# Expert items of a fused attention, experts and MLP kernel: h turned by VectorE and moved through DRAM, down products an item later, weights loaded by GpSimd

## The edit

TensorE no longer transposes h. VectorE turns it in 32x32 blocks from PSUM into SBUF (`turn_h`), SyncE writes it to a DRAM buffer (`write_h`, 512 KB) and reads it back with the blocks moved to the other partition quarters (`read_h`, four transfers of 128 KB); ScalarE's relu writes the result into the PSUM banks that the transposes used. The contraction rows of x, w1 and w2 are dealt to partitions as `(p k)`, so that a weight matrix is one transfer with one contiguous piece per partition. Down products come two items behind the up products instead of one. SyncE loads the rows of x, GpSimd the weights and wfold; wfold is loaded and split after the expert weights instead of at the start. The diff, without the semaphore declarations, the first expert's load and some moved lines:

```diff
@@ -50,6 +50,7 @@
...
+    h_d = nc.dram_tensor("h_turned", [2 * P, F], fp32).ap()
     wfold_d = nc.dram_tensor("wfold_rows", [NJ * P, DM], fp32).ap()
     ctx = ExitStack()
...
@@ -221,17 +222,20 @@
...
         f_ht = [tensor_at(f"f_ht_{y}", half_at + 2 * DM + y * F, F, fp32r).rearrange("p (j t) -> p j t", j=FC) for y in range(2)]
-        f_h = cols(take(F), F)
+        take(F)
         f_in = cols(take(FR * XW), FR * XW).rearrange("p (r w) -> p r w", r=FR)
         align()
         x2_at = take(8 * XW)
         x2 = cols(x2_at, 8 * DM).rearrange("p (b g w) -> p b g w", b=2, w=QW)
-        assert 8 * DM >= NJ * DM
-        wfold_sb = tensor_at("wfold", x2_at, NJ * DM, fp32).rearrange("p (i c) -> p i c", c=DM)
+        wfold_sb = tensor_at("wfold", stage_at, NJ * DM, fp32).rearrange("p (i c) -> p i c", c=DM)
         align()
         x2t_at = take(2 * KC * BANK)
         x2t = [tensor_at(f"x2t_{y}", x2t_at + y * KC * BANK, KC * BANK, fp32r).rearrange("p (k t) -> p k t", k=KC) for y in range(2)]
         wh_at = take(2 * NJ * DM)
+        HR = 3
+        hb = [cols(wh_at + i * F, F) for i in range(2)]
+        hr = [cols(wh_at + (2 + i) * F, F) for i in range(HR)]
+        assert (2 + HR) * F <= 2 * NJ * DM and F == NQ * 2 * P
         xb = [cols(turn_at, DM), cols(row_sel_at, DM), cols(take(DM), DM)]
         ids_f = cols(take(2 * NT), 2 * NT).rearrange("p (t w) -> p t w", w=2)
         m3_early, m3t_early, mo_early, fo_at = fold_place(fold_at, EARLY)
...
@@ -455,7 +453,8 @@
...
-        X2_ITEM = 14
+        X2_ITEM = 18
+        LAG = 2
         assert ready_item(0) < X2_ITEM and X2_ITEM + 4 < NS - 3
...
@@ -545,16 +544,34 @@
...
-            def load_expert(e):
-                if e:
-                    sp.wait_ge(w_split[0], 2 * e)
+            def load_first_expert():
+                sp.dma_start(stage[0], w1[0].rearrange("(p k) f -> p (k f)", k=KC)).then_inc(wgp_loaded, 16)
+                sp.dma_start(stage[1], w2[0].rearrange("(p j) c -> p (j c)", j=FC)).then_inc(mo_loaded, 16)
+
+            def load_rows(i):
+                sp.wait_ge(tx_done, i - XR + 1)
+                if i >= FR:
+                    sp.wait_ge(y_stored, 16 * (i - FR + 1))
+                row = sp.value_load(src_i[0:1, i:i + 1], min_val=0, max_val=E * CAP - P)
                 for x in range(NQ):
-                    sp.dma_start(stage[0][x * QP:(x + 1) * QP, :].rearrange("p (k f) -> p k f", k=KC), rows_by_quad(w1[e], x)
-                                 ).then_inc(w_loaded[0], 16)
-                if e:
-                    sp.wait_ge(w_split[1], 2 * e)
-                sp.dma_start(stage[1].rearrange("p (j c) -> p j c", c=DM), w2[e].rearrange("(j p) c -> p j c", p=P)
-                             ).then_inc(w_loaded[1], 16)
+                    sp.dma_start(x_blocks(i, x), xs_d[bass.ds(row, P), x * QW:(x + 1) * QW].rearrange("(g t) w -> t g w", t=QP)
+                                 ).then_inc(xin_ready[i % XR], 16)
+                sp.dma_start(f_in[:, i % FR, DM:XW], xs_d[bass.ds(row, P), DM:XW]).then_inc(xin_ready[i % XR], 16)
+
+            def write_h(i):
+                sp.wait_ge(th_done, 2 * i + 2)
+                if i >= 2:
+                    sp.wait_ge(h_loaded[(i - 2) % HR], 16 * NQ * ((i - 2) // HR + 1))
+                sp.dma_start(h_d[i % 2 * P:(i % 2 + 1) * P, :], hb[i % 2]).then_inc(h_written, 16)
+
+            def read_h(i):
+                if i >= HR:
+                    sp.wait_ge(relu_done, 2 * (i - HR + 1))
+                sp.wait_ge(h_written, 16 * (i + 1))
+                for x in range(NQ):
+                    sp.dma_start(hr[i % HR][x * QP:(x + 1) * QP, :].rearrange("p (s w) -> p s w", s=NQ),
+                                 h_d[i % 2 * P:(i % 2 + 1) * P, x * 2 * P:(x + 1) * 2 * P].rearrange("(s f) w -> f s w", s=NQ)
+                                 ).then_inc(h_loaded[i % HR], 16)
             for k in range(K * U - K):
                 load_qk(k + K)
...
@@ -632,17 +649,11 @@
...
-            load_expert(1)
-            for i in range(2):
-                sp.wait_ge(fold_stored[i], 16 * NJ // 2)
-            sp.dma_start(wfold_sb, wfold_d.rearrange("(i p) c -> p i c", p=P)).then_inc(wfold_loaded, 16)
-            for e in range(2, E):
-                load_expert(e)
-            for i, src in enumerate((m1, m2)):
-                sp.wait_ge(w_split[i], 2 * E)
-                for x in range(NQ):
-                    sp.dma_start(m_raw[i][x * QP:(x + 1) * QP, :].rearrange("p (k j) -> p k j", k=KC), rows_by_quad(src, x)
-                                 ).then_inc(m_loaded, 16)
+            for i in range(NS):
+                write_h(i)
+                if i + XR < NS:
+                    load_rows(i + XR)
+                read_h(i)
             for n in range(1, NB):
                 sp.wait_ge(y_stored, 16 * ready_item(n))
...
@@ -838,6 +849,18 @@
             pool.wait_ge(w_split[0], 1)
             nc.gpsimd.tensor_tensor(w1_ring[1][:, 0], stage[0], w1_ring[0][:, 0].bitcast(fp32), ALU.subtract
                                     ).then_inc(w_split[0], 1)
+            def load_next(i, e):
+                pool.wait_ge(w_split[i], 2 * e)
+                if e == E:
+                    nc.gpsimd.dma_start(m_raw[i], (m1, m2)[i].rearrange("(p k) j -> p (k j)", k=KC)).then_inc(m_loaded, 16)
+                elif i == 0:
+                    nc.gpsimd.dma_start(stage[0], w1[e].rearrange("(p k) f -> p (k f)", k=KC)).then_inc(w_loaded[0], 16)
+                else:
+                    nc.gpsimd.dma_start(stage[1], w2[e].rearrange("(p j) c -> p (j c)", j=FC)).then_inc(w_loaded[1], 16)
+
+            pool.wait_ge(xin_ready[1], 16 * (NQ + 1))
+            for i in range(2):
+                load_next(i, 1)
             pool.wait_ge(fold_done, NJ)
             for i in range(2):
                 pool.wait_ge(fold_stored[i], 16 * NJ // 2)
...
@@ -845,19 +868,23 @@
...
                 for i, part in enumerate((w1_ring, w2_ring)):
-                    pool.wait_ge(w_loaded[i], w_landed(i, e))
+                    pool.wait_ge(w_loaded[i], 16 * e)
                     if e > 1 and i == 0:
                         pool.wait_ge(fy_done, first)
                     split(part[0][:, e % 2], part[1][:, e % 2], stage[i], w_split[i], 2 * e)
-                if e == 1:
-                    pool.wait_ge(wfold_loaded, 16)
-                    split(wfold_half[0], wfold_half[1], wfold_sb, wfold_split, 0)
+                    load_next(i, e + 1)
             first = pool.value_load(beg[0:1, E - 1:E], min_val=1, max_val=NS)
-            pool.wait_ge(m_loaded, 32 * NQ)
+            pool.wait_ge(m_loaded, 32)
             pool.wait_ge(fy_done, first)
             for i in range(2):
                 split(m_half[i][0], m_half[i][1], m_raw[i].rearrange("p (k j) -> p k j", k=KC), m_split, 2 * i)
+            pool.wait_ge(m_split, 2)
+            nc.gpsimd.dma_start(wfold_sb, wfold_d.rearrange("(i p) c -> p i c", p=P)).then_inc(wfold_loaded, 16)
+            pool.wait_ge(wfold_loaded, 16)
+            pool.wait_ge(relu_done, 2 * NS)
+            pool.wait_ge(h_written, 16 * NS)
+            split(wfold_half[0], wfold_half[1], wfold_sb, wfold_split, 0)
             def take_ids(n):
...
@@ -1153,19 +1173,22 @@
             def copy_xt(i):
                 act.wait_ge(tx_done, i + 1)
+                if i:
+                    act.wait_ge(h_done, 2 * i)
                 nc.scalar.copy(f_xt[0].rearrange("p k t -> p (k t)"), psum[:, 0, 0:DM]).then_inc(xt_hi, 1)
             def relu_h(i):
+                act.wait_ge(h_loaded[i % HR], 16 * NQ * (i // HR + 1))
+                rows = hr[i % HR].rearrange("p (s j t) -> p j s t", s=NQ, j=FC)
                 for half in range(2):
-                    act.wait_ge(h_done, 2 * i + half + 1)
-                    if half == 0 and later(i):
-                        act.wait_ge(th_done, 2 * i)
-                    nc.scalar.activation(f_h[:, half * BANK:(half + 1) * BANK], psum[:, 1 + half, :],
-                                         ACT.Relu).then_inc(relu_done, 1)
+                    if later(i):
+                        act.wait_ge(ht_lo, 2 * i - 1 + half)
+                    nc.scalar.activation(psum[:, 3 + half, :].rearrange("p (j s t) -> p j s t", j=4, s=NQ),
+                                         rows[:, 4 * half:4 * half + 4], ACT.Relu).then_inc(relu_done, 1)
             def copy_ht(i):
                 for half in range(2):
-                    act.wait_ge(th_done, 2 * i + half + 1)
+                    act.wait_ge(relu_done, 2 * i + half + 1)
                     if half == 0 and later(i):
                         act.wait_ge(fy_done, i)
                     nc.scalar.copy(f_ht[0][:, 4 * half:4 * half + 4, :].rearrange("p j t -> p (j t)"),
...
@@ -1189,25 +1211,26 @@
             act.wait_ge(table_ready, 1)
             copy_xt(0)
             fold_rows(NJ - 1, fold_out_late)
-            relu_h(0)
             copy_xt(1)
-            copy_ht(0)
```

(90 more changed lines are left out.)

## The computation

```python
# x: [3072, 384], from a recurrence with decay over (4, 8, 768, 48)
logits = x @ w_gate                          # 8 experts
expert_idx = argmax(logits, axis=1)
gate_w = softmax(logits)[expert_idx]
for e in range(8):                           # w1[e]: [384, 1024], w2[e]: [1024, 384]
    h = maximum(x[mask] @ w1[e], 0.0)        # up products
    out[mask] = gate_w * (h @ w2[e])         # down products
a = out @ m1;  b = out @ m2                  # [3072, 1024]
result = ((a * b) @ m3) @ m_out              # float32
```

## The kernel as it stood

| what | value |
|---|---|
| profiled execution | 949.93 us, span 948.2 us |
| TensorE matmuls busy | 893.3 us (94%) |
| VectorE, ScalarE, GpSimd busy | 454.1, 408.2, 396.9 us |
| up products, L1987 | 558 matmuls, 135.6 us |
| down products, L2009 | 744 matmuls, 135.0 us |
| ScalarE's copy of half an h, L1171 | 62 times, mean 591 ns |
| GpSimd's split of a weight matrix, L770 and L772 | 2.76 and 6.81 us |

### One profiled run, no edit

The page is one execution under the profiler, slowest core; times in us unless marked ns, Lnnn a source line. Parts: engine busy times, 40 slices in busy tenths (PEclk is TensorE's granted clock), DMA queues, the critical chain, the costliest instruction groups (busy, mean ns, idle before and its releaser), DMA issues.

```text
span 948.2 us, 18139 instructions
## 1 busy us (share of the span) xinstructions
PE 893.3 (94%) x6634; PEld 792.4 (84%) x6634; DVE 454.1 (48%) x753; ACT 408.2 (43%) x617; POOL 396.9 (42%) x232
## 2 busy tenths in 40 slices
PE   1789999989999999999999999999999999999996
PEld 1578988878988768889999999998988888898986
DVE  4979989989977332323233332342414141413220
ACT  5788888868772512223232222331323131313221
POOL 7557566567554345948438726800000101010101
PEclk9999999999999999999999999999999999999999
DMA  9714644444284349576276647320101102000000
GB/s 241 145 26 85 120 92 85 111 106 88 61 219 182 117 141 255 154 174 144 78 183 136 168 125 171 82 68 9 43 26 28 40 5 63 1 34 1 34 1 33
DMA packets 190874, 91.80 MB, mean 97 GB/s; under 512 B 166336, under 2 KB 183616, under 8 KB 190784
## 3 DMA queue, kind: packets, MB, share of 16 engines
q1 hardware_dynamic: 158864, 66.40, 29.7%
q10 hardware_dynamic: 28848, 14.69, 6.3%
q0 software_dynamic: 3072, 9.49, 2.6%
HBM read 71.74 MB, written 18.81 MB: 95 GB/s over the span
## 4 chain that ended last, share of the span: by engine, by line
PE 75%; DVE 9%; ACT 4%; issue 4%; POOL 3%; DMA 3%; ACTq 1%; DVEq 0%; POOLq 0%
PE psum L2039 21%; PE psum L2009 12%; PE psum L1987 11%; PE psum L2051 11%; PE psum L455 6%; PE psum L1896 3%; PE psum L1829 3%; PE psum L1855 3%; DMA arena<-x_by_expert 3%; PE psum L1847 1%; DVE arena L1331 1%; PE psum L1866 1%; PE psum L1813 1%; ACTq L1143 1%; DVE arena L1254 1%
## 5 line engine op out<-in xcount | busy, mean ns | idle before, releaser
L2039 PE MATMUL psum<-x2t,ring 128*128 128x512 f32 x864 | 197.4, 390 | 0.7 <-DVE arena L1638 0.7
L2039 PEld LDWEIGHTS psum<-x2t,ring 128*128 128x128 f32 x864 | 161.9, 188 | 34.4 <-DVE arena L1638 1.0
L874 POOL DMA_INDIRECT out_dram<-arena x24 | 23.1, 963 | 305.1 <-ACT arena L1232 305.1
L2009 PE MATMUL psum<-ring,f_ht 128*128 x744 | 135.0, 336 | 1.6 <-DVE f_ht L1658 1.6
L1987 PE MATMUL psum<-ring,f_xt 128*128 x558 | 135.6, 396 | 1.0 <-DVE f_xt L1652 1.0
L2009 PEld LDWEIGHTS psum<-ring,f_ht 128*128 128x128 f32 x744 | 130.4, 188 | 4.7 <-issue 2.5
L455 PE MATMUL psum<-arena 128*128 128x128 f32 x760 | 102.2, 281 | 30.7 <-DVE arena L1254 19.3
L1713 DVE TENSOR_TENSOR ab_f<-psum,a_sb 128x512 f32<-128x512 f32 x48 | 33.2, 692 | 194.9 <-ACT a_sb L1222 194.9
L1987 PEld LDWEIGHTS psum<-ring,f_xt 128*128 128x128 f32 x558 | 102.6, 188 | 22.1 <-issue 1.4
L455 PEld LDWEIGHTS psum<-arena 128*128 128x128 f32 x760 | 86.9, 144 | 39.3 <-POOL arena L700 19.3
L2051 PE MATMUL psum<-wfold_half,ab 128*128 128x384 f32 x576 | 101.0, 334 | 0.0
(11 more groups left out here) (180 smaller groups left out, 1345.6 us busy)
## 6 DMA issues: line engine op xcount, KB each, us to landing
stage<-in_moe_w_dram SPq DMA_DIRECT2D x32, 384.0 KB, 6.8
stage<-in_moe_w_dram SPq DMA_DIRECT2D x8, 1536.0 KB, 8.1
y_dense<-arena ACTq DMA_DIRECT2D x31, 194.0 KB, 3.0
arena<-x_by_expert ACTq DMA_DIRECT2D x112, 48.0 KB, 2.4
arena<-in_a_re_dram SPq DMA_DIRECT2D x24, 192.0 KB, 3.8
arena<-in_a_im_dram SPq DMA_DIRECT2D x24, 192.0 KB, 4.0
arena<-in_q_dram SPq DMA_DIRECT2D x24, 192.0 KB, 2.7
arena<-in_k_dram SPq DMA_DIRECT2D x24, 192.0 KB, 3.6
```

Of the source, the lines that this page charges most:

```text
L2009: last = mm(psum[:, 5, 0:DM], f_ht[x][:, j, :], w2_ring[y][:, bass.ds(pr, 1), j * DM:(j + 1) * DM].rearrange("p o c -> p (o c)"), start=(j ...
L2039: last = mm(psum[:, bank, :], m_half[m][x][:, kc, j * P:(j + 1) * P], x2t[y][:, kc, :], start=(kc == 0 and x + y == 0), stop=(kc == KC - 1 ...
```

## A guess before measuring

TensorE was taken as the limit through the expert items. 948.8 - 27 (transposes) + 8 (filling) + 2 (end) + 1.5 (splits) + 10 (stalls) = about 943.5 us; predicted 944 us, 8 times in 10 between 928 and 966.

## Timing with the edit

Run time went up by 3.0%.

The changed kernel takes 977.94 us (median of 4 runs, 973.86 to 980.63) against 948.49 us: a ratio of 1.0298, 95% interval 1.0274 to 1.0321. It is 29 us slower, outside the range of 928 to 966 us.

A forecast was written before the change was run, and what follows sets the result against it.

The forecast's parts named there:

- 27 us saved by 31 times 0.87 us of transposes: On TensorE, the eight transposes of h, 0.87 us, leave each of 31 expert items: 27 us off.
- 6 to 14 us of stalls from late landings: Expert items: reads land late in bursts while weights load, stalling 0.2 to 0.5 us an item; 10 us in the sum.
- the trip as some 14 us: From an item's up products through turn, store of y, row issues, reads of h and relu steps: some 14 us.
- the 16.6 us that two items of TensorE's work cover: With a lag of two items, down products want h after 16.6 us, hiding the path with two to three us spare.
- 1 to 2 us for late splits: An expert of three items leaves the weight split 1 to 2 us late, once; 1.5 us in the sum.
- 8 and 2 us for filling and emptying the pipe: Once only: three up products before the first down, 8 us; two downs next to each other at the end, 2 us.
- The DMA engines saturate: Rival: each round trip of h grows by 6 us or more, kernel ends near 962 us; chance of slower 0.36.
- items of 9.3 to 9.6 us: Expert items if the DMA engines saturate: each takes 9.3 to 9.6 us, against 9.17 us before.
- the 90% that the prediction had expected: DMA engines some 90% busy while weights load, since h adds 1 MB of traffic an item.

## Afterwards

### Why the prediction was wrong

The main cause of the 29 us: the trip of h through DRAM lands too late while expert weights are loaded. In the changed kernel (977.9 us) removing the trip alone gave 942.5 us, removing 11/12 of the weights' bytes alone gave 941.2 us. With 8 buffers of y in place of 6 (974.3 us, not told from 977.9) the same two removals gave 932.0 and 937.5 us: beside the weights the trip costs 42 us. In the changed kernel's trace reads of h landed after 7.5 us while a weight matrix was being loaded and after 2.7 us when none was.

1. **27 us saved by 31 times 0.87 us of transposes: right.** With the trip gone, or hidden by a lag of three items and deferred reads, an item takes 8.30 us in the chain in place of 9.17.
2. **6 to 14 us of stalls from late landings: the step that failed.** The prediction took the trip as some 14 us, from transfers that landed after 2.1 and 2.9 us in the trace before, and set it against the 16.6 us that two items of TensorE's work cover. In the changed kernel the trip took 19.6 us in the item of the chain that is shown. The store of y took 5.4 us in the median in place of 2.9. For the read of h, 128 KB, the price was that of a 48 KB load of rows, 2.1 us; such loads still took 2.1 us, but the read took 3.5 in the median and over 7 in the chain. The landing of the write was not in the sum at all; it took 4.3 us in the median and 7.6 and 8.9 us in the chain of the first two items. TensorE stood still for 31 us in front of the down products, in 12 waits of up to 3.8 us.
3. **The price of a stall was too low as well: the lower clock was left out.** Behind a gap of TensorE the granted clock was 0.50, and down products took 6.03 us in place of 4.19. From 354 to 674 us TensorE was busy for 282.3 us; the same matmuls without a gap would take 31 times 8.30 us and 4.1 us more, 261.4 us. So of 58.6 us lost in that stretch, filling and late splits included, 37.7 are standing still and some 21 are longer work. The mean granted clock there was 0.94, in the kernel before 1.00, which is about 19 us of full-speed work in 320 us: the clock explains nearly all of the 21.
4. **1 to 2 us for late splits: the right order by itself.** GpSimd splits an expert's w1 only after the down products that used its place, and those are now an item later. TensorE waited for this twice, 3.2 us in all, with the trip and also with the trip gone. But the splits matter more beside the trip: letting them start after the up products instead brought the version with 8 buffers from 974.3 to 961.1 us (9 us by the ratios). That is more than the 3.2 us, and it may come from the weights' transfers, which start after a split and so moved with it; this is not shown.
5. **8 and 2 us for filling and emptying the pipe: about right as a sum.** With the trip gone and 8 buffers the kernel took 932.0 us where the full saving would give 921.5: 10.5 us for filling, emptying and splits together, against 11.5 forecast.
6. **"The DMA engines saturate" as the way to the other side: the right direction, and half of the mechanism.** Its round trip longer by 6 us came true (19.6 in place of 14), though its items of 9.3 to 9.6 us were too short: with the filling, an item took 10.3 us on average (its own item times add up to 961 to 970 us, of which it named 962). The engines were full only in bursts: 76% of their time was taken between 440 and 620 us, with a share of 1.09 in single windows of 2 us. The version with a lag of three, an early split of w1 and deferred reads kept them 93% busy at 267 GB/s, close to the 90% that the prediction had expected, and ran at 8.30 us an item, 938.7 us in all. So what failed was not that the bytes don't fit, but that nothing in the order of work left room for their landings: a lag of two items, a load of rows that waits for a store of y, and reads that stand behind both in SyncE's order.

No single change of the order or the lag sufficed. Reads before rows gave 984.7 us, rows issued by ScalarE 987.9 us (both made VectorE wait over 150 us for x), a lag of three alone 970.1 us (TensorE waited for GpSimd's splits instead). The early split alone, at a lag of two and with 8 buffers, gave 961.1 us. A lag of three with the early split gave 950.9 us with a wide spread (934.7 to 956.5); with SyncE no longer waiting for each write to land before it issued the next, it was 938.7 us.

Why half of h (935.0 us) frees almost the whole loss is open between its bytes and the two issues that fall away with it; the issues alone are not the 42 us, since the version with 1/12 of the weights' bytes kept them all and took 937.5 us. Weights in pieces of 3 KB in place of 12 KB changed nothing (972.2 us).

### What to carry to other kernels

A round trip through DRAM is to be priced by landings under the load that the change itself makes, and by transfers of its own size, not by the medians of smaller ones in the quieter kernel before; here 2.1 and 2.9 us became 3.5 to 5.4 us in the median and over 7 us where it counted. If a transfer is to be hidden, look at every wait that stands ahead of it in its queue's order, and deepen the lag, the buffers and the releases (here those of the weights) together. Issue the write of one item and the read of the one before, so that no queue waits for what it has just sent.

### What the hardware showed that I had not expected

- With 267 GB/s at 93% of the DMA engines' time (440 to 600 us) the kernel was faster than with 236 GB/s at 76% (440 to 620 us): high occupancy was no limit by itself.
- One SBUF to SBUF transfer of 32 KB held SyncE's queue for about 0.6 us. With 16 of them an item the kernel was 6.7% slower than before; with the trip through DRAM and the rows issued by ScalarE as well, it was 4.4% slower, though that moves twice the bytes.
- VectorE's turn of x with its rows read 3 elements apart took 714 ns where it took 586 ns before; between 430 and 640 us it was not on the path in the kernel of 938.7 us.
